# Attention, rational FFN and soft MoE on one core: products with V issued two units at a time

### What is the reference?

```python
def _attn_ref(q, k, v, centroids):            # q, k, v: (2, 8, 768, 64), float32
    scale = 1.0 / np.sqrt(D)
    # q_assign, k_assign: nearest of 16 centroids by cosine (argmax over einsum of normalised rows)
    mask = q_assign[:, :, :, None] == k_assign[:, :, None, :]
    scores = scale * np.matmul(q, k.transpose(0, 1, 3, 2))
    scores = np.where(mask, scores, -1000000000.0)
    scores = scores - np.max(scores, axis=-1, keepdims=True)
    attn = np.exp(scores)
    attn = attn / (np.sum(attn, axis=-1, keepdims=True) + 1e-09)
    return np.matmul(attn, v).astype(np.float32)

def reference(**kwargs):
    attn_out = _attn_ref(**attn_kwargs)
    x = np.ascontiguousarray(attn_out.transpose(0, 2, 1, 3)).reshape(B * S, H * D)
    x = _moe_ref(x=x, **moe_kwargs)           # g(x @ w_in) @ w_out, g a rational function
    return _moe2_ref(x=x, **moe2_kwargs)      # soft mixture of 8 experts
```

### What does the change do?

Units are numbered `u` = 0 to 11 in a step. In units 1 to 4, which also hold raw transposes, the product with V of the unit before is issued as it was. In units 6, 8, 10 and 0 (of the next step) those of the two units before are issued one behind the other, and in units 5, 7, 9 and 11 none is. In a unit with two products the second maximum tile is issued behind them rather than ahead of them.

```diff
+        def products_back(u):
+
+            return (1,) if 1 <= u <= 4 else (2, 1) if u % 2 == 0 else ()
...
                         for part in range(2):
                             if i is not None:
                                 scores(n, part)
-                            if tiles:
+                            if tiles and not (part == 1 and i is not None and len(products_back(u)) == 2):
                                 max_tile(*tiles[part])
                                 if s == -1 and u < 8:
                                     keep_warm(1, sbank[0])
                         if i is not None:
-                            if n >= 1:
-                                pv(n - 1)
+                            for back in products_back(u):
+                                if n >= back:
+                                    pv(n - back)
+                            if tiles and len(products_back(u)) == 2:
+                                max_tile(*tiles[1])
                             if n >= T + 2 and (n - T - 2) % T == 0:
                                 zsum((n - T - 2) // T)
...
+                pv(UNITS - 2)
                 pv(UNITS - 1)
                 zsum(UNITS // T - 1)
```

### Where does the old version spend its time?

The page is one execution under the profiler, slowest core; times in us unless marked ns, Lnnn a source line. Parts: engine busy times, 40 slices in busy tenths (PEclk is TensorE's granted clock), DMA queues, the critical chain, the costliest instruction groups (busy, mean ns, idle before and its releaser), DMA issues.

```text
span 616.2 us, 8731 instructions
## 1 busy us (share of the span) xinstructions
PE 581.8 (94%) x3012; PEld 397.2 (64%) x3012; DVE 457.9 (74%) x787; ACT 355.6 (58%) x646; POOL 191.1 (31%) x140
## 2 busy tenths in 40 slices
PE   8778999999999999988999998999999999978993
PEld 7644556565656555547888887888888888753331
DVE  6475767686767776768999999999999999953003
ACT  5426566766676656756666666666676666531202
POOL 8915768686959597500000000000000000000000
PEclk9799999999999999999999999999999999996998
DMA  8999389888794854361777876755557755587985
GB/s 183 243 287 241 97 261 231 281 185 287 167 302 116 285 142 157 134 276 56 275 289 302 300 282 241 302 206 203 176 179 266 270 205 200 178 323 265 364 308 204
DMA packets 74975, 142.80 MB, mean 232 GB/s; under 512 B 31834, under 2 KB 42164, under 8 KB 68788
## 3 DMA queue, kind: packets, MB, share of 16 engines
q1 hardware_dynamic: 73144, 141.73, 70.4%
q10 hardware_dynamic: 1788, 0.53, 0.5%
HBM read 101.81 MB, written 19.92 MB: 198 GB/s over the span
## 4 chain that ended last, share of the span: by engine, by line
PE 68%; DVE 17%; ACT 4%; issue 2%; POOL 2%; SPq 2%; DMA 1%; POOLq 0%; ACTq 0%; DVEq 0%
PE bank L821 13%; PE bank L808 13%; PE bank L1121 10%; PE bank L1135 10%; PE bank L1085 5%; PE bank L514 3%; PE bank L487 3%; DVE hd L764 2%; DVE hd L767 2%; DVE gh L761 2%; DVE gl L770 2%; DVE hw L744 2%; POOL psm L963 2%; PE bank L1046 2%; PE bank L1033 2%
## 5 line engine op out<-in xcount | busy, mean ns | idle before, releaser
L808 PE MATMUL bank<-xhl,wr 128*128 128x512 f32 x576 | 138.3, 389 | 0.0
L1422 DVE TENSOR_REDUCE pmax<-bank 128x1 f32<-128x384 f32 x192 | 103.1, 553 | 42.6 <-PE bank L1085 42.4
L808 PEld LDWEIGHTS bank<-xhl,wr 128*128 128x128 f32 x576 | 107.9, 188 | 23.2 <-issue 0.6
L1259 ACT ACTIVATE pr<-bank 128x384 f32<-128x384 f32 x192 | 91.0, 495 | 50.8 <-PE bank L1121 47.2
L821 PE MATMUL bank<-wr,gh 128*128 128x512 f32 x384 | 118.4, 389 | 0.0
L963 POOL TENSOR_TENSOR psm<-pr,psm 128x768 f32<-128x768 f32 x56 | 102.5, 1830 | 26.0 <-ACT pr L1259 24.8
L1121 PE MATMUL bank<-ops 128*128 128x384 f32 x384 | 105.6, 361 | 1.0 <-DMA ops<-mrow 1.0
L1121 PEld LDWEIGHTS bank<-ops 128*128 128x128 f32 x384 | 63.9, 188 | 30.1 <-ACT pr L1259 15.0
L1135 PE MATMUL bank<-pr,vn 128*64 128x384 f32 x384 | 83.0, 511 | 0.0
L821 PEld LDWEIGHTS bank<-wr,gh 128*128 128x128 f32 x384 | 72.1, 188 | 14.9
L821 PE MATMUL bank<-wr,gl 128*128 128x512 f32 x192 | 75.2, 392 | 4.7 <-DVE gl L770 2.9
(11 more groups left out here) (167 smaller groups left out, 689.6 us busy)
## 6 DMA issues: line engine op xcount, KB each, us to landing
wr<-w_kept_dram SPq DMA_DIRECT2D x48, 1024.0 KB, 4.8
w_kept_dram<-wsplit SPq DMA_DIRECT2D x32, 512.0 KB, 4.4
wea<-in_moe_w_dram SPq DMA_DIRECT2D x32, 512.0 KB, 6.0
ops<-hi SPq DMA_DIRECT2D x48, 192.0 KB, 4.5
wec<-in_moe_w_dram SPq DMA_DIRECT2D x16, 512.0 KB, 5.8
wraw<-in_moe_w_in_dram SPq DMA_DIRECT2D x16, 256.0 KB, 4.3
wraw<-in_moe_w_out_dram SPq DMA_DIRECT2D x16, 256.0 KB, 4.1
web<-in_moe_w_dram SPq DMA_DIRECT2D x8, 512.0 KB, 7.1
```

The costliest lines, as they stand in the source:

```text
L808: last = pe.matmul(hbank[n % HB][:, :], wr[:, n % WR, 0, w_, kd * P:(kd + 1) * P], xhl[:, c, x_, kd, :], start=(i_ == 0), stop=(i_ == len( ...
L1259: act.activation(pr[:, n % PR, head, :], sbank[e % SR][:, 0:HALF], ACT.Exp, scale=SCALE).then_inc(exp_done, 1)
L1422: dve.tensor_reduce(pmax[:, half, rest // 2, rest % 2:rest % 2 + 1], maxbank(m, idx)[:, 0:HALF], AX.X, ALU.max).then_inc(mx_taken, 1)
```

### What were the times without the change?

| | |
|---|---|
| median of 3 executions | 618.19 us |
| profiled execution, its time | 618.02 us |
| its span | 616.2 us |
| TensorE (PE) busy, whole span | 581.8 us, 94% |
| PE busy from 120 to 240 us | 120.00 of 120.00 us |
| VectorE (DVE) busy from 120 to 160 us | 30.47 of 40.00 us |
| ScalarE (ACT) busy from 120 to 160 us | 27.11 of 40.00 us |
| GpSimd (POOL) busy from 120 to 160 us | 29.63 of 40.00 us |
| granted TensorE clock, 80 to 320 us | 1.00 |

### Faster or slower?

New time over old: 1.0056, so slower.

The changed kernel took 621.51 us (median of 15 executions) beside 617.52 us for the kernel before: the ratio is 1.0056, with a 95% interval of 1.0033 to 1.0078. It is slower, by about 4 us, where a gain of 5.7 us was forecast. A ratio is taken over the fast executions alone and is not the quotient of the two medians. So the cost is small, somewhere between nothing and 5 us, and what has to be explained is where the turns worth 9.3 us went.

What follows compares the result with a forecast made beforehand. TensorE was taken to set the pace where the change acts. Turns saved, 9.3 us, less waits of 2.1 and 1.5 us, net 5.7 us: 618.2 to 612.5, rounded up to 613 us, 8 times in 10 between 608 and 619.

Steps and rivals of the forecast that it cites:

- the turns worth 9.3 us: TensorE's switches between full-width matmuls and narrow V products: 4.8 us going in, 3.0 and 1.5 us coming out.
- 3.6 us of new waits: TensorE waits set against the gain: 2.1 us for the transpose of the maxima, 1.5 us for VectorE and banks.
- What one turn costs: At the products with V on TensorE: going in costs 0.15 us, coming out 0.19 us.
- How many turns are saved: 32 pairs save the way in; units 7 and 11 save 16 ways out, units 5 and 9 count half.
- Waits in unit 8: Transpose waits 0.35 us for the moved tile in six steps; VectorE and banks cost 0.3 us in five steps.
- That TensorE sets the pace throughout: Where the change acts, TensorE is busy from 120 to 240 us at full clock, its matmul chain without a gap.
- That the first step is like the others: Not stated outright: all 32 pairs were counted at 0.15 us going in, with no separate term for the first step.
- The strongest way to the other side: VectorE's reductions and ScalarE's exponentials lag in dense units, each pair losing 0.5 us: 625 us; slower by over 1%, 0.08.

Runs made afterwards that it cites:

- the profile that had full clock there: Changed kernel with SyncE sending the last step's second row of maxima ahead of the wait for GpSimd's last split and the stores: 617.38 us, ratio 0.9962.
- the second profile of the changed kernel: The changed kernel run once more without a further edit, against the kernel before: 619.17 us, ratio 1.0007 (0.9977 to 1.0037).
- the two sets: Two timings of the unedited changed kernel against the kernel before: 621.51 beside 617.52 us (ratio 1.0056), then 619.17 beside 618.04 us (ratio 1.0007).

### Why was the prediction wrong?

The prediction was 613 us, a gain of 5.7 us made of 9.3 us for turns saved less 3.6 us of new waits. The main cause of the measured outcome is in two parts. The turns saved are mostly given back inside each step, to new turns that the moved maximum tile brings and to a wait for VectorE, so that a middle step falls by only 0.17 us (29.74 to 29.57); and what is saved elsewhere meets two stretches that TensorE doesn't set, the last step and the first. With the last row of maxima sent ahead of GpSimd's last splits and SyncE's stores, the last step of the changed kernel fell from 21.4 to 17.55 us; with the products of the first step issued one by one, the stretch from its unit 9 to unit 2 of the next fell from 15.08 to 14.17 us, the length of the kernel before. Timed, the two kernels with the row sent first are equal, 617.36 us without the change and 617.38 us with it, so with the last step's wait gone the change still gains nothing; in the profiles the first two steps lose what the later ones gain.

- *What one turn costs* (0.15 us into the products with V, 0.19 us out): right. Two products take 1.44 us in the chain, one 0.80 us. Where hardly a small item stands between, from the sixth step's unit 8 to the last step's unit 2, the changed kernel saves 1.54 us (39.29 to 37.75) with six pairs, which is four or five turns in and out, of 0.34 us. The Trainium skill says in "TensorEngine Tiling (Array Packing)", section "Key Properties", that a change of the tiling mode drains the engine. The trace agrees with a cost at these places, in numbers 0.15 and 0.19 us; it can't tell a drain of the mode from a change in the kind of matmul (a float32 product is recorded twice, a full-width matmul once), which falls on the same places.
- *How many turns are saved* (the way in for each of 32 pairs, the way out for 16 and half of it for 16 more, and no new turn anywhere): this is the first step that failed, since it put the turns that the moved tile brings at nothing. The old turns did go: unit 5 lost 0.79 us, a product with its way in, and the pair of unit 6 holds the same product at 0.64 us. Only the half way out behind unit 5 was not there to save, as the first scores behind its cluster matmuls take 0.55 us with or without the product. But in units 6, 8 and 0 the moved tile stands between the products and other work that had followed them directly: the tile took 0.37 us rather than 0.18 us, and in unit 8 the row sum 0.80 us rather than 0.65 us. In unit 0 most of it comes back, as the raw transposes behind the tile take 0.33 us rather than 0.48 us. That is 0.19 + 0.34 + 0.04, some 0.57 us in each step, half of the 1.16 us that the forecast counted as saved in one. So units 5 to 8 became longer, 10.49 to 10.89 us, while the rest of the step became 0.57 us shorter.
- *Waits in unit 8* (0.35 us for the transpose of the maxima, 0.3 us for VectorE): the first didn't come, since the moved tile and the row sum with their turns last as long as the tile's reduction, and the second did, at 0.27 us (an estimate of 0.4 us with the slow start behind it). With the tile kept ahead of the pair, unit 6 lost its turn, and in unit 8 a longer wait for VectorE stood in the place of the turns: a middle step of 29.39 us, 0.18 us less. So in unit 8 VectorE holds TensorE up in either order.
- *That TensorE sets the pace throughout* ("busy all the time from 120 to 240 us"): true of that window, wrong of the last step of the attention, and this is the step that turned the sign. From unit 7 of the next-to-last step GpSimd runs without a gap for 15 us, SyncE's four stores wait for it, and the last row of maxima stands behind them in the queue. From GpSimd's first addition there to TensorE's first scores of the last step's second half it is 21.86 us before and 21.87 us after. So TensorE's savings there became waiting, 2.4 us instead of 1.0 us, and behind the longer wait the granted clock fell to 0.50, its level of 1.2 GHz, for over 3 us. With the tile kept ahead of the pair the wait was 2.63 us but the clock did not fall, and the last step took 20.12 us, beside 18.88 us before and 21.37 to 21.51 us in the changed kernel: about half of the loss is the wait and half the clock. The wait was in the trace of the kernel before and wasn't looked at. With the products single in the last step alone it stayed (1.83 us); with the row sent first it was gone in both kernels.
- *That the first step is like the others*: wrong. It has three tiles in each unit from unit 5. A product between them had covered VectorE's reductions; without it TensorE waits 0.58 us for a bank and 0.53 us for the maxima, and unit 9 takes 2.93 us with the product and without. Units 6 to 8 took 10.98 us in the profile that had full clock there rather than 9.93 us, and unit 9 to unit 2 of the next step 15.1 us rather than 14.15 us. In two of the four profiles with the products paired in that step and the tile moved, the clock fell behind those waits for over 3 us, and the second stretch then took 16.7 us.
- *The strongest way to the other side* (VectorE and ScalarE fall behind in every pair): not what happened. In a middle step VectorE holds TensorE up in unit 8 alone, and GpSimd, which wasn't named, sets the last step.

The sum by the second profile of the changed kernel, beside the first profile of the kernel before, from unit 9 of the first step to the last row sum: +1.67 (first two steps) - 0.68 (four middle steps) - 1.54 (steps almost without items) + 2.49 (last step) = +1.94 us; in its first profile +3.92 us, with the clock's second fall in the first step. Ahead of unit 9 comes about 1.06 us more in the first step (23.61 against 22.55 us where neither has a long wait or a fall of the clock), so some 3 and 5 us in all. The timed medians were +4.0 and +1.1 us. What stays open: how often the clock falls in the first and the last step, since it did in some profiles and not in others, and with it how large the mean loss is. Open as well is how much of the difference between the two sets is the wait in unit 5 of the first step, which was 0 to 2.92 us in the changed kernel and its variants and 0 and 1.44 us in the two profiles without the change, and how much is what follows the attention, which has the same code in all and took 337.1 to 340.2 us in the eight profiles.

### What carries over to other kernels?

Count a saved change of mode from the neighbours in the new order, not from the old order: it is saved only if what now stands beside has the mode of what is left, and a small piece of work moved to hide a wait can bring two changes back, one ahead of it and one behind. Before adding up what a faster engine saves over all steps, look at the last and the first step by themselves: follow the last wait for a transfer back through its queue, since a chain through another engine that takes the same time before and after swallows all of it. And work that stands between dependent pieces may be the cover of a wait; moving it away can save nothing, and the clock may fall as well.

### What did the runs show of the hardware?

The clock can fall behind rather short waits, but need not. In the second profile of the changed kernel (windows of the last step: window, length, busy us and counts of PE, PEld, DVE, ACT and POOL, granted clock, DMA share, GB/s):

```profile
262.00:265.00 3.00, 1.36 (x8) 0.65 (x4) 2.19 (x5) 2.60 (x7) 0.00 (x0) 1.00 1.00 398
265.00:267.00 2.00, 1.22 (x6) 0.84 (x8) 2.00 (x4) 0.57 (x2) 0.00 (x0) 0.99 0.72 194
267.00:270.00 3.00, 3.00 (x11) 1.30 (x8) 1.21 (x3) 0.87 (x3) 0.00 (x0) 0.50 0.98 407
```

and in the kernel with the pairs but the tile ahead of them:

```profile
263.00:266.00 3.00, 0.90 (x4) 0.57 (x4) 2.53 (x4) 2.15 (x5) 0.00 (x0) 1.00 0.90 360
266.00:268.00 2.00, 1.47 (x8) 0.99 (x10) 2.00 (x4) 0.82 (x3) 0.00 (x0) 1.00 0.78 211
268.00:271.00 3.00, 3.00 (x18) 1.64 (x16) 1.33 (x3) 2.10 (x7) 0.00 (x0) 1.00 0.99 412
```

In the first, TensorE stood still for 2.42 us up to 265.78 us, worked at full clock for another microsecond, and only then fell to half for over 3 us, when it was busy without a gap. In the second it stood still for 2.63 us up to 266.53 us and kept the full clock throughout. At this place the kernel before kept it with a wait of 1.01 us, and with the products single in the last step it fell behind 1.83 us. So the length of the wait doesn't tell by itself whether the clock falls: three waits of 0.58, 0.53 and 0.53 us (to 0.01 us) in the first step were followed by half clock in two profiles and by full clock in two others. What decides it these runs don't show. The Trainium skill, "TensorE: Matmul & The Clock Gate", section "Part 1: The HAM clock gate", gives two levels, full and half, and says that activity is what releases the half clock. The rows agree on the two levels, with 1.00 and 0.50. They also show that most of the half clock is paid after the wait, by the work behind it: eight records of products take 2.56 to 2.58 us there and 1.51 us elsewhere.
